# Attention scores of rotated heads: float32 over two row halves in place of a three-way float32r split

### What is the reference?

```
q_rot, k_rot = rotate(q), rotate(k)            # x1*cos - x2*sin, x1*sin + x2*cos
scores = q_rot @ k_rot^T / sqrt(64)            # per batch and head, 576 x 576
attn = exp(scores - rowmax); attn /= (sum(attn) + 1e-9)
x = attn @ v                                   # heads side by side: 4 x 576 x 512
h = relu(x @ w_in)                             # 4 x 576 x 1024
gate = sigmoid(conv3(h, conv_w))               # depthwise over the positions
y = (h * gate) @ w_out
```

### Which lines change?

The rotated queries and keys stay unsplit float32. Tile `R` holds queries of a pair's two heads (rows 0 to 63 and 64 to 127) in one slot and their keys in the next; the factor 1/sqrt(64) is in the tables. `RX` is a copy with the two row halves exchanged, made by two DMA moves per slot. A score matmul contracts over 64 rows: keys 0 to 287 in the lower half of the array's rows, keys 288 to 575 in the upper half. The tail tile puts each head in its own half of the output rows, so its four matmuls have four parts of the array. The split on ScalarE and VectorE, the copies of the tail queries, the zeroing of KL and QT, and the waits that belong to them go. The layout of the inputs on the host follows.

```diff
-        cos_t, sin_t = sb("cos_t", [128, S], F32), sb("sin_t", [128, S], F32)
-        scale_q = sb("scale_q", [128, 2], F32)
+        cos_t, sin_t = sb("cos_t", [128, 2, S], F32), sb("sin_t", [128, 2, S], F32)
...
-        Q, K = sb("Q", [128, H, S], F32R), sb("K", [128, H, S], F32R)
-        KL = sb("KL", [128, H, S], F32R)
-        QT = sb("QT", [128, 2, 128], F32R)
+        R, RX = sb("R", [128, H, S], F32), sb("RX", [128, H, S], F32)
...
+        def head_rows(n):
+            return slice(n * D, (n + 1) * D)
+        def operands(n, half):
+            return R if n == half else RX
...
-            def move_kl(g, j):
-            def move_q(g, j):
-            def move_k(g, j):
...
+            def swap_heads(b, j):
+                for n in range(2):
+                    sp.dma_start(RX[head_rows(n), j, :], R[head_rows(1 - n), j, :]).then_inc(swapped[j // 2], 16)
...
-                for j in range(1, H + 3):
-                    if j <= H:
-                        sp.wait_ge(rope_lo, b * H + j)
-                        if starting:
-                            move_kl(b, j - 1)
-                        if j - 1 + ahead < H:
-                            load_qk(b, j - 1 + ahead, starting)
-                        if not starting:
-                            move_kl(b, j - 1)
-                    if 2 <= j <= H + 1:
-                        move_q(b, j - 2)
-                    if j >= 3:
-                        move_k(b, j - 3)
+                for j in range(1, H + 1):
+                    sp.wait_ge(rotated, b * H + j)
+                    if j - 1 + ahead < H:
+                        load_qk(b, j - 1 + ahead, starting)
+                    swap_heads(b, j - 1)
...
-                    if i == FULL:
-                        nc.tensor.matmul(out, QT[:, 0, :], K[:, h, cols], start=True, stop=False)
-                        nc.tensor.matmul(out, QT[:, 0, :], KL[:, h, cols], start=False, stop=False)
-                        nc.tensor.matmul(out, QT[:, 1, :], K[:, h + 1, cols], start=False, stop=False)
-                        last = nc.tensor.matmul(out, QT[:, 1, :], KL[:, h + 1, cols], start=False, stop=True)
-                    else:
-                        nc.tensor.matmul(out, Q[:, h, qc], K[:, h, cols], start=True, stop=False)
-                        last = nc.tensor.matmul(out, Q[:, h, qc], KL[:, h, cols], start=False, stop=True)
+                q, k = 2 * pair, 2 * pair + 1
+                qc = slice((i % (FULL + 1)) * 128, min((i % (FULL + 1)) * 128 + 128, S))
+                for n in range(2) if i == FULL else [int(i > FULL)]:
+                    for half in range(2):
+                        rows, cols = head_rows(half), slice(half * HALF, (half + 1) * HALF)
+                        x = operands(n, half)
+                        out = banks[head_rows(n) if i == FULL else slice(0, 128), 2 * (t % 2) + half, 0:HALF]
+                        last = nc.tensor.matmul(out, x[rows, q, qc], x[rows, k, cols], start=True, stop=True)
...
-            def rope_high(g, j, starting=False):
-            def rope_low(g, j, starting=False):
-            def set_tails(g, pair):
...
-                nc.vector.tensor_tensor(c, c, w, ALU.add).then_inc(rope_sum, 1)
+                nc.vector.tensor_tensor(R[:, j, :], c, w, ALU.add).then_inc(rotated, 1)
```

More of the change, by code:

```diff
@@ L90, in rope_attention_conv_gated_mlp @@
         T0, PV0 = 4, 4
-        tables_in, consts_in = sem("tables_in"), sem("consts_in")
+        cos_in, sin_in, consts_in = sem("cos_in"), sem("sin_in"), sem("consts_in")
         waits_met = sem("waits_met")
@@ L103, in rope_attention_conv_gated_mlp @@
         cos_done = sem("cos_done")
[L104 to L110, removed]
+        rotated = sem("rotated")
+        swapped = [sem(f"swapped_{pair}") for pair in range(PAIRS)]
         scores = sem("scores")
@@ L130, in rope_attention_conv_gated_mlp @@
         N_GROUPS = PAIRS * len(GROUPS)
[L131 to L139, removed]
+        N_TABLES, N_CONSTS = 16, 16
+        LOAD_DMA = 32 * PAIRS
+        def head_rows(n):
+            return slice(n * D, (n + 1) * D)
+        def operands(n, half):
+            return R if n == half else RX
         def p_tile(pair, i):
@@ L296, in prepare @@
                         load_v(0, 1)
-            sp.dma_start(cos_t[:, :], cos_table).then_inc(tables_in, 16)
-            sp.dma_start(sin_t[:, :], sin_table).then_inc(tables_in, 16)
-            sp.dma_start(scale_q[:, :], q_scale).then_inc(tables_in, 16)
+            sp.dma_start(cos_t[:, :, :], cos_table).then_inc(cos_in, 16)
+            sp.dma_start(sin_t[:, :, :], sin_table).then_inc(sin_in, 16)
             prepare(0, starting=True)
@@ L329, in score_tile @@
                     pe.wait_ge(exps, b * N_SCORES + (t - 1))
[L330 to L334, removed]
[L335 to L342 removed]
+                q, k = 2 * pair, 2 * pair + 1
[6 more added lines that the diff above has]
+                        last = nc.tensor.matmul(out, x[rows, q, qc], x[rows, k, cols], start=True, stop=True)
                 last.then_inc(scores, 1)
[L345 to L347 removed]
             def score(b, pair, i):
                 if i == 0:
[L351 to L354, removed]
+                    pe.wait_ge(swapped[pair], (b + 1) * 64)
                 score_tile(b, tiles_before(pair, i), pair, i)
@@ L481, in load_table @@
             def load_table(func):
-                nc.scalar.activation(table_out[:, :], scale_q[:, 0:1], func)
+                nc.scalar.activation(table_out[:, :], cos_t[:, 0, 0:1], func)
             def x_high(b, pair):
@@ L542, in gated_mlp @@
                         u_high(b, n - 2)
-                    if not last and n % 2 == 1 and 3 <= n <= 2 * (H - GAP) + 1:
-                        rope_high(b + 1, GAP + n // 2 - 1)
                 if not last:
@@ L556, in weights_high @@
                 nc.scalar.activation(hi, raw, ACT.Copy).then_inc(w_hi_done, 1)
-            act.wait_ge(tables_in, N_TABLES)
-            for j in range(H):
-                rope_high(0, j, starting=True)
+            act.wait_ge(cos_in, N_TABLES)
             for tile in FIRST_TILES[:-1]:
@@ L563, in _ @@
             act.wait_ge(consts_in, N_CONSTS)
-            act.wait_ge(rope_lo, H)
+            act.wait_ge(rotated, H)
             attention(0, True)
             for b in range(B - 1):
-                for j in range(GAP):
-                    rope_high(b + 1, j)
                 x_high(b, PAIRS - 1)
@@ L593, in times_cos @@
                 dve.wait_ge(*rope_loaded(g, j))
-                nc.vector.tensor_tensor(c, c, cos_t[:, :], ALU.mult).then_inc(cos_done, 1)
+                nc.vector.tensor_tensor(c, c, cos_t[:, j % 2, :], ALU.mult).then_inc(cos_done, 1)
             def times_sin(g, j):
                 _, w = rope_buffers(j, False)
-                nc.vector.tensor_tensor(w, w, sin_t[:, :], ALU.mult).then_inc(sin_done, 1)
-            def set_tails(g, pair):
[L602 to L606, removed]
+                nc.vector.tensor_tensor(w, w, sin_t[:, j % 2, :], ALU.mult).then_inc(sin_done, 1)
             def max_tile(b, pair, i):
@@ L676, in attention @@
                     turn(b, t - BEHIND)
-                    pair, i = tile_at(t)
-                    if i == TILES - 1 and pair + 1 < PAIRS:
-                        set_tails(b, pair + 1)
                     for pair in range(PAIRS - 1):
@@ L693, in gated_mlp @@
                         rope_add(b + 1, GAP + n // 2 - 1)
-                    if not last and n % 2 == 1 and 3 <= n <= 2 * (H - GAP) + 1:
-                        rope_low(b + 1, GAP + n // 2 - 1)
                     if not last and n % 2 == 1 and n // 2 < H - GAP:
@@ L698, in gated_mlp @@
                         times_sin(b + 1, GAP + n // 2)
-                    if not last and n == TAIL_STEP:
-                        set_tails(b + 1, 0)
                 if not last:
                     first_maxima(b + 1)
-            TAIL_STEP = 12
             def first_maxima(b):
@@ L729, in normalise_group @@
                     nc.vector.tensor_scalar(p, p, recip[:, i:i + 1], None, ALU.mult).then_inc(first_normed, 1)
-            for n in range(2):
-                nc.vector.memset(KL[other_rows(n), n::2, :].bitcast(F32), 0.0).then_inc(kl_zeroed, 1)
             for x in (x_hi, x_lo):
                 nc.vector.memset(x[:, :, 0:S + 2:S + 1].bitcast(F32), 0.0).then_inc(padded, 1)
-            dve.wait_ge(tables_in, N_TABLES)
+            dve.wait_ge(cos_in, N_TABLES)
             times_cos(0, 0, starting=True)
@@ L751, in _ @@
                     rope_add(b + 1, j)
-                for j in range(GAP):
-                    rope_low(b + 1, j)
                 x_low(b, PAIRS - 1)
@@ L814, in gated_mlp @@
                         u_low(b, n - 2)
-            nc.gpsimd.memset(QT[:, :, :].bitcast(F32), 0.0).then_inc(zeroed, 1)
-            pool.wait_ge(tables_in, N_TABLES)
+            pool.wait_ge(sin_in, N_TABLES)
             for j in range(H):
@@ L839 @@
```

(14 more changed lines are left out.)

27 lines of the change are left out of this document (3 added, 24 removed).

### Where does the old version spend its time?

How to read it: one execution, slowest core, us unless ns; L and a number is a source line. 1 busy time by engine, 2 the same in 40 slices (tenths; PEclk the granted TensorE clock), 3 DMA queues, 4 the chain that set the end, 5 groups by cost and what they waited for, 6 DMA issues and landing times.

```text
span 566.9 us, 16249 instructions
## 1 busy us (share of the span) xinstructions
PE 452.4 (80%) x6784; PEld 403.6 (71%) x6784; DVE 421.8 (74%) x796; ACT 279.3 (49%) x655; POOL 199.0 (35%) x277
## 2 busy tenths in 40 slices
PE   0045678877999698878999698887999698887996
PEld 0034656666999577677999486676999576677996
DVE  6978477777995987876995979887995977945541
ACT  1232555435665544535575544435575453525552
POOL 4412577532331243421332245421232243521321
PEclk9999988799999597997999689899999687999999
DMA  6898321034767111232757102233667101200011
GB/s 208 215 265 245 156 86 66 22 96 127 191 175 211 43 45 44 86 122 81 206 156 235 42 9 81 84 109 108 186 179 209 53 23 67 86 3 1 2 43 42
DMA packets 24362, 62.47 MB, mean 110 GB/s; under 512 B 3296, under 2 KB 7392, under 8 KB 21984
## 3 DMA queue, kind: packets, MB, share of 16 engines
q1 hardware_dynamic: 24288, 61.43, 35.7%
HBM read 42.55 MB, written 4.72 MB: 83 GB/s over the span
## 4 chain that ended last, share of the span: by engine, by line
PE 48%; DVE 22%; issue 10%; DMA 8%; ACT 5%; POOL 4%; SPq 1%; POOLq 0%; DVEq 0%; ACTq 0%
PE banks L369 14%; DVE neg_max L613 6%; PE banks L341 6%; DVE turned L642 5%; PE banks L401 5%; PE banks L403 4%; PE banks L402 4%; PE banks L342 4%; DVE conv L653 3%; PE banks L385 3%; PE banks L387 3%; PE banks L386 3%; DMA xs<-qk_swapped_dram 3%; DVE x_lo L647 2%; POOL P L775 2%
## 5 line engine op out<-in xcount | busy, mean ns | idle before, releaser
L478 ACT ACTIVATE P<-banks,neg_max 128x576 f32<-128x576 f32 x144 | 106.7, 741 | 135.4 <-DVE neg_max L613 134.7
L341 PE MATMUL banks<-K,Q 128*128 128x288 f32 x256 | 97.9, 393 | 72.9 <-ACT P L478 39.5
L613 DVE TENSOR_REDUCE neg_max<-banks 128x1 f32<-128x576 f32 x144 | 106.9, 743 | 48.2 <-PE banks L342 40.5
L341 PEld LDWEIGHTS banks<-K,Q 128*128 128x128 f32 x256 | 58.5, 228 | 100.5 <-issue 51.4
L775 POOL TENSOR_SCALAR P<-P,recip 128x576 f32<-128x576 f32 x124 | 91.7, 750 | 104.6 <-DVE recip L630 104.6
L779 POOL TENSOR_TENSOR u_lo<-u,u_hi 128x288 fp32r<-128x288 f32 x64 | 59.1, 924 | 173.0 <-ACT u_hi L511 173.0
L642 DVE STREAM_TRANSPOSE turned<-P 128x576 f32<-128x576 f32 x144 | 109.3, 761 | 3.8 <-PE banks L369 3.7
L369 PE MATMUL banks<-turned,V 32*64 32x160 f32 (+1 forms) x4608 | 104.4, 309 | 8.8 <-issue 5.4
L369 PEld LDWEIGHTS banks<-turned,V 32*64 32x64 f32 x4608 | 84.0, 139 | 21.9 <-issue 17.5
L653 DVE SCALAR_TENSOR_TENSOR conv<-banks,taps,conv 128x288 f32<-128x288 f32 x128 | 65.6, 513 | 42.5 <-ACT conv L500 42.2
L385 PE MATMUL banks<-x_hi,wi_hi 128*128 128x290 f32 x256 | 79.0, 308 | 15.9 <-DVE u L661 12.5
(11 more groups left out here) (50 smaller groups left out, 634.2 us busy)
## 6 DMA issues: line engine op xcount, KB each, us to landing
V<-v_rows_dram SPq DMA_DIRECT2D x16, 1152.0 KB, 6.5
xc<-qk_dram SPq DMA_DIRECT2D x28, 288.0 KB, 2.9
xs<-qk_swapped_dram SPq DMA_DIRECT2D x28, 288.0 KB, 4.3
KL<-Q SPq DMA_DIRECT2D x32, 144.0 KB, 4.3
Q<-K SPq DMA_DIRECT2D x32, 144.0 KB, 4.2
K<-K SPq DMA_DIRECT2D x32, 144.0 KB, 3.8
y_dram<-y_sb SPq DMA_DIRECT2D x8, 576.0 KB, 3.3
wi_raw<-w_in_dram SPq DMA_DIRECT2D x1, 2048.0 KB, 8.1
```

The lines of the kernel that those rows point to most:

```text
L341: nc.tensor.matmul(out, Q[:, h, qc], K[:, h, cols], start=True, stop=False)
L478: nc.scalar.activation(dst, src, ACT.Exp, bias=neg_max[:, c:c + 1], scale=1.0, accum_out=row_sum[:, c:c + 1]).then_inc(exps, 1)
L613: nc.vector.tensor_reduce(out=neg_max[:, c:c + 1], in_=banks[:, 2 * (t % 2):2 * (t % 2) + 2, 0:HALF], axis=AX.XY, op=ALU.max, negate=True) ...
```

### How fast was the old version?

| what | before |
|---|---|
| median of 3 runs | 565.9 us (564.88 to 567.16) |
| profiled execution, its own time | 568.65 us |
| its span | 566.9 us |
| TensorE busy, matmul | 452.4 us (80%) |
| TensorE busy, weight load | 403.6 us (71%) |
| VectorE busy | 421.8 us (74%) |
| ScalarE busy | 279.3 us (49%) |
| GpSimd busy | 199.0 us (35%) |
| mean granted TensorE clock | 0.93 |
| chain that ended last, by engine | PE 48%, DVE 22%, issue 10%, DMA 8%, ACT 5%, POOL 4% |
| score matmuls of K (L341), 256 | 97.9 us busy, 393 ns each |
| score matmuls of KL (L342), 256 | 85.2 us busy, 343 ns each |
| V product (L369), 4608 recorded | 104.4 us busy, 309 ns each |
| moves KL<-Q, Q<-K, K<-K, 32 each | 144 KB each, 4.3, 4.2 and 3.8 us to landing |

### Faster or slower?

Change in run time: -0.42%.

| what | before | after |
|---|---|---|
| median, lowest to highest, 12 runs each | 566.62 us (564.88 to 570.83) | 564.3 us (563.03 to 567.4) |
| ratio, 95% interval | | 0.9958 (0.994 to 0.9977) |
| profiled execution, its own time | 568.65 us | 563.03 us |
| its span | 566.9 us | 561.2 us |
| mean granted TensorE clock | 0.93 | 0.908 |

The change made the kernel 0.4% faster, 2.3 us where 17 were forecast. The two profiled executions lie further apart than the medians (563.03 us is the lowest of its twelve), so sums over stages explain 5.7 us, not 2.3.

What follows compares the result with a forecast made beforehand. Bounds: the DMA queue at the start, TensorE in attention tiles with a V chunk, VectorE in the others, TensorE busy 46.91 of 51 us in the MLP. Sum: 565.9 - 10 + 2 - 3 - 6 = 549 us, range 540 to 560.

Steps and rivals of the forecast that it cites:

- -10 us at the start: Start of the kernel: fewer, independent moves, no split, earlier weight loads; about -10 us, passed on to the end.
- +2 for the score tiles: Attention: two concurrent float32 matmuls replace four float32r ones; 60 chunk slots cost 0 to +5 us, taken as +2.
- -3 for the tail copies: Attention: the tail copies, 0.49 us each, three per batch on a full VectorE, go; -3 us.
- -6 for the MLPs: First steps of each MLP with preparation: VectorE loses about 5 us, TensorE idle some 4 us; -2 each, -6.
- the main gain: Start of the kernel: the largest term of the sum, about -10 us.
- The DMA queue sets the pace: Start: the DMA queue, nearly full up to 60 us, bounds it through a KL move, then the wi_raw load.
- 6 forecast: Start: VectorE's rotations end perhaps 6 us sooner.
- The estimate of 0.50 to 0.62 us for a tile: Attention: a new score tile is two records of 288 columns, 0.24 to 0.31 us each, priced from the V product.

### Why was the prediction wrong?

The forecast was 549 us (540 to 560), 17 us faster; the change measured 564.3 us against 566.62, ratio 0.9958. It was summed from -10 us at the start, +2 for the score tiles, -3 for the tail copies and -6 for the MLPs. The direction was right, and so were the main gain and its place. Two terms failed: the MLPs gave nothing, and the new score matmuls cost some 8 us in place of 2. That cost is the main cause of the small result, and most of it comes because more of the attention runs at 1.2 GHz. With the old matmul form put back in the otherwise new kernel it took 558.06 us (0.9813); with the new form alone in the old kernel, 578.29 us (1.0185); and with the new kernel's score matmuls issued twice in the tiles that have no part of the V product, so that the mean granted clock rose from 0.908 to 0.967, 554.4 us (0.9783).

- **Start, -10 us forecast: right, and a little small.** Up to the first MLP the kernel after needs 114.8 us in place of 128.1; with the scatter of such traces the gain is 11 to 16 us. VectorE's rotations end 5.8 us sooner (6 forecast), the first maximum comes 7.7 us earlier, and the wait of 6.06 us for the MLP's weights is gone. Issuing that load earlier in the old kernel gave 6.2 us by itself (0.9891). "The DMA queue sets the pace" is half of it: the queue in turn waited for VectorE, 9.2 us for the first head's low part before it issued the next load, and 5.8 us for its sum after the change. With VectorE's low part narrowed to one column the old kernel was no faster (569.07 us, 1.0019), and VectorE then waited up to 2.8 us for a load.
- **MLP, -6 us forecast: wrong.** The prediction took TensorE's 4 idle us in an MLP, saw 5 us of VectorE work leave it, and booked 2 us for each of three. The stage is 140.4 us over three batches before and 140.5 after. With the split left out of those batches in the old kernel, 4.1 us of VectorE work gone shortened the stage by 1.0 us on average, and the time not measurably (0.9974, interval 0.9937 to 1.001). TensorE is busy 42 of 46.5 us there, and most of its idle time was not VectorE's to give. Idle time of the bound engine beside a busy one is no proof that the one waits for the other.
- **Score tiles, +2 us forecast: right at full clock, wrong where the clock falls.** The estimate of 0.50 to 0.62 us for a tile was low (0.69), but two gaps went as well, and a tile with a chunk of the V product takes 1.98 us, not 2.02. What the sum lacked is the granted clock: it priced the matmuls at 2.4 GHz alone. A head pair's first V chunk comes behind four tiles with little TensorE work. This one step took 1.6 to 1.7 us in the new kernel with the clock held up by doubled matmuls, and up to 3.6 at 1.2 GHz with either form; four of nine were over 2 us before, and all nine were over 2.6 after, 27.3 us against 21.0 (14.7 with the clock held). The old and the new matmuls in the new kernel then need the same for three batches (377.7 and 377.2 us); not doubled, they need 383.5 and 389.6, which is 6.1 us apart. The doubling itself is dearer in the old form, by 3.8 us, so not all of this is the clock's; about 5 of the 6.1 us, in these steps, are. The Trainium skill, page "TensorE: Matmul & The Clock Gate", Part 1, says that the default state is the throttled one and activity releases it; the trace agrees, with 103 us of the span at the low clock, and 36 us once the idle tiles had work.
- **And the tiles between output steps, which the sum left out.** A 64-row float32 tile between 128-row matmuls costs 0.89 us in place of 0.53, and tiles 0 to 5 of three batches took 37.5 us in place of 34.9. A float32r tile of the same 64-row form is shorter and costs 0.53, with the same steps of 0.23 and 0.24 us into and out of it, so these belong to the form. The Trainium skill, page "TensorEngine Tiling (Array Packing)", section "Key Properties", says that a change of the tiling mode drains the engine. The trace agrees where 128-row matmuls are on one side; between the 64-row tiles and the 32-row V product it shows no gap (0.34 us from the last score record to the first of V, the same as from one score record to the next).
- **Tail copies, -3 us forecast: half at most.** In the new kernel with the old matmuls the step where the copies stood went from 1.84 to 1.75 us, but the next one from 1.76 to 1.84, so nothing is won beside the chunks. In the first pair of a batch 0.4 to 0.5 us are left, 1.4 us over the three later batches.

What stays open: why the new form lets the clock fall for longer. Its tiles keep TensorE busy longer than the old ones (0.69 against 0.53 us), yet 103 us against 80 are at 1.2 GHz, and 92 with the old form in the new kernel. Also open is how much of the start's gain is ScalarE's part, which stood ahead of each load; and whether the MLP's small relief is there in the new kernel and hidden by a granted clock of 0.96.

### What carries over to other kernels?

Price a change of TensorE's work at both clock levels, and look for the stretches where the engine has little to do just ahead of its heavy work: if the granted clock falls there, what follows is dearer (here one step of 3.62 us in place of 1.59), and idle repetition of matmuls can pay (here 554.4 us against 564.3) or not (568.46 us in the old kernel, 1.0005). Look at what a single DMA queue waits for ahead of each load: moving one weight load ahead gave more (6.2 us) than the whole change of the scores (2.3), and the loads of the next heads stood behind the split of the first. Before booking a gain from relieving one engine, find the row in which the bound engine waits for it.

### What did the hardware show that was not expected?

- Adding TensorE work, up to 0.69 us per tile to 64 tiles, made the kernel 10 us faster; the same addition to the old kernel cost as much as it won (1.0005).
- Shorter tiles brought more of the low clock: with 64-row float32r tiles 154 us were at 1.2 GHz (mean clock 0.859), 75 with those tiles repeated. Even at 0.859 they were 18 us faster than the float32 form. But it is not the length alone, since the old, shorter tiles had less of it than the float32 ones (80 and 92 us against 103).
- Two 64-row float32 matmuls of 288 columns, each seen as two records 0.34 us apart, ran fully side by side in the two row halves, at 0.69 us a tile at 2.4 GHz and 1.26 us at 1.2 GHz.
- A 64-row tile among 128-row matmuls has steps of 0.23 us into it and 0.24 us out of it, where 128-row matmuls follow each other at 0.13, in float32 and in float32r. It costs 0.89 us in float32 and 0.53 in float32r; the four 128-row matmuls that it replaces cost 0.53.
- VectorE's operations are stretched beside GpSimd's at the start: a cosine product that takes 0.76 us alone took 1.95 us, and a low part of one column 1.35 us in place of 0.22, ending with GpSimd's product.
